# Low parts of x's own blocks in layer one: ten subtractions moved from GpSimd to VectorE

## The diff under test

Of the six pairs of layer one, five had the low parts of their own blocks written by GpSimd and the last one by VectorE. Now VectorE writes all six, at the same spot of the list, with the same two instructions for each pair. The semaphore of GpSimd's share goes, and the waits of TensorE go to VectorE's counter. Layer two is as it was, and so are the sum blocks, which GpSimd writes.

```diff
-    def raw_by_dve(layer, b, i):
-
-        return layer == 1 or (b, i) == (B - 1, HALF - 1)
-
-    def xr_n(layer, b, i):
-
-        return x_n(layer, b, i) - (NPAIR - 1 if raw_by_dve(layer, b, i) else 0)
...
             if what in ("turn_x", "turn_x2"):
-                return dve_xr, 2 * xr_n(*stage[1:])
+                return dve_xr, 2 * x_n(*stage[1:])
...
                     e.wait_ge(pool_xl, 2 * x_n(int(x >= NE), b, HALF - 1))
-                    for i in range(HALF):
-                        pair = (int(x >= NE), b, i)
-                        e.wait_ge(dve_xr if raw_by_dve(*pair) else pool_xr, 2 * xr_n(*pair))
+                    e.wait_ge(dve_xr, 2 * x_n(int(x >= NE), b, HALF - 1))
...
-                elif what == "lo_x" and n[3] == 0 and raw_by_dve(*n[0:3]):
+                elif what == "lo_x" and n[3] == 0:
                     lo_x(*n[0:3])
...
-                elif what == "lo_x" and n[3] == 0 and not raw_by_dve(*n[0:3]):
-                    _, b, i, _ = n
-                    a0, cut = xa_n(0, b, i), slice(i * P, (i + 1) * P)
-                    one, two = blocks(acc[:, b * QT + i, :]), blocks(acc[:, b * QT + HALF + i, :])
-                    e.wait_ge(act_x, a0 + 1)
-                    raw.tensor_tensor(x_lo[b][:, 0:2, :, cut].rearrange("p a c t -> p (a c) t"), one,
-                                      x_hi[b][:, 0:2, :, cut].rearrange("p a c t -> p (a c) t").bitcast(F32),
-                                      ALU.subtract).then_inc(pool_xr, 1)
-                    e.wait_ge(act_x, a0 + 2)
-                    raw.tensor_tensor(x_lo[b][:, 2, :, cut], two[:, 2:4, :], x_hi[b][:, 2, :, cut].bitcast(F32),
-                                      ALU.subtract).then_inc(pool_xr, 1)
```

More of the change, by code:

```diff
@@ L547, in build @@
         pool_sink, pool_pack = semaphore("pool_sink"), semaphore("pool_pack")
-        pool_x, pool_xr, pool_xl = semaphore("pool_x"), semaphore("pool_xr"), semaphore("pool_xl")
+        pool_x, pool_xl = semaphore("pool_x"), semaphore("pool_xl")
         pool_up, pool_dn = semaphore("pool_up"), semaphore("pool_dn")
```

## The computation

```python
a = softmax(masked(q @ k.T / sqrt(64)))          # 2 batches, 8 heads, 768 positions, window 128, 4 sinks
x = (a @ v) as 1536 tokens x 512
P = exp(x @ w_gate - max), normalised 8 times over rows and columns
out1 = sum over 8 experts e of P[:, e] * (relu(x @ w1[e]) @ w2[e])       # w1[e] 512x1024, w2[e] 1024x512
out  = relu(out1 @ w_in) ** 2 @ w_out                                     # w_in 512x2048, w_out 2048x512
```

## Baseline

| what | value |
|---|---|
| time, median of 3 | 1417.43 us (1417.23 to 1420.24) |
| the profiled execution, its own time | 1419.05 us |
| its span | 1417.0 us |
| granted TensorE clock, mean | 0.996 |
| TensorE busy | 1382.2 us (98%) |
| VectorE busy | 792.1 us (56%) |
| ScalarE busy | 516.6 us (36%) |
| GpSimd busy | 516.1 us (36%) |

### One profiled run, no edit

The page is one execution under the profiler, slowest core; times in us unless marked ns, Lnnn a source line. Parts: engine busy times, 40 slices in busy tenths (PEclk is TensorE's granted clock), DMA queues, the critical chain, the costliest instruction groups (busy, mean ns, idle before and its releaser), DMA issues.

```text
span 1417.0 us, 19442 instructions
## 1 busy us (share of the span) xinstructions
PE 1382.2 (98%) x7303; PEld 1217.7 (86%) x7303; DVE 792.1 (56%) x1506; ACT 516.6 (36%) x1152; POOL 516.1 (36%) x507
## 2 busy tenths in 40 slices
PE   6989999999999999999999999999999999999998
PEld 5667798898899899989999998898998988888887
DVE  4775366545555555555455555545554676665665
ACT  5675432333233333322333332233333454323221
POOL 5453432563233323422332343233323263433310
PEclk9999999999999999999999999999999999999999
DMA  6430010001011101110110011011000010100102
GB/s 138 98 81 19 31 45 30 31 30 46 30 31 42 33 31 31 45 31 30 32 44 31 30 37 39 30 31 45 31 31 30 16 45 30 46 30 30 31 1 89
DMA packets 72595, 55.92 MB, mean 39 GB/s; under 512 B 40240, under 2 KB 60720, under 8 KB 72496
## 3 DMA queue, kind: packets, MB, share of 16 engines
q1 hardware_dynamic: 72352, 54.62, 13.1%
q10 hardware_dynamic: 144, 0.00, 0.0%
HBM read 51.46 MB, written 3.15 MB: 39 GB/s over the span
## 4 chain that ended last, share of the span: by engine, by line
PE 90%; DVE 4%; issue 2%; ACT 2%; POOL 1%; DMA 1%; DVEq 0%; ACTq 0%; POOLq 0%
PE bank L862 45%; PE bank L841 39%; PE bank L737 1%; PE bank L711 1%; PE bank L746 1%; PE bank L770 1%; ACT hid_hi L1052 1%; DVE part L1226 1%; DVE part L1242 1%; DVE acc L1261 1%; PE bank L779 0%; ACT prob L1070 0%; POOL acc L1493 0%; DVE prob L1311 0%; DMA words<-in_n_sink 0%
## 5 line engine op out<-in xcount | busy, mean ns | idle before, releaser
L1258 DVE SCALAR_TENSOR_TENSOR acc<-bank,gate,acc 128x512 f32<-128x512 f32 x336 | 251.8, 750 | 280.3 <-PE bank L862 273.5
L862 PE MATMUL bank<-dn_hi,hid_hi 128*128 128x512 f32 x960 | 375.0, 391 | 7.9 <-DVE acc L1261 4.6
L862 PE MATMUL bank<-dn_hi,hid_lo 128*128 128x512 f32 x960 | 379.3, 395 | 0.0
L841 PE MATMUL bank<-x_hi,up_hi 128*128 128x384 f32 x1120 | 377.3, 337 | 1.7 <-ACT part L1029 1.2
L862 PE MATMUL bank<-dn_lo,hid_hi 128*128 128x512 f32 x960 | 378.0, 394 | 0.0
L841 PE MATMUL bank<-x_lo,up_hi 128*128 128x384 f32 x1120 | 376.1, 336 | 0.0
L841 PE MATMUL bank<-x_hi,up_lo 128*128 128x384 f32 x1120 | 374.8, 335 | 0.0
L841 PEld LDWEIGHTS bank<-x_hi,up_hi 128*128 128x128 f32 x1120 | 210.3, 188 | 18.5 <-ACT part L1029 4.5
L841 PEld LDWEIGHTS bank<-x_lo,up_hi 128*128 128x128 f32 x1120 | 210.3, 188 | 13.8
L862 PEld LDWEIGHTS bank<-dn_hi,hid_hi 128*128 128x128 f32 x960 | 180.4, 188 | 40.5 <-DVE acc L1261 8.4
L862 PEld LDWEIGHTS bank<-dn_hi,hid_lo 128*128 128x128 f32 x960 | 180.2, 188 | 38.1
(11 more groups left out here) (128 smaller groups left out, 1085.4 us busy)
## 6 DMA issues: line engine op xcount, KB each, us to landing
up_raw<-in_moe_w SPq DMA_DIRECT2D x32, 512.0 KB, 3.3
dn_raw<-in_moe_w SPq DMA_DIRECT2D x32, 512.0 KB, 3.6
up_raw<-in_moe_w_in SPq DMA_DIRECT2D x8, 512.0 KB, 3.6
dn_raw<-in_moe_w_out SPq DMA_DIRECT2D x8, 512.0 KB, 3.5
q_raw<-in_q SPq DMA_DIRECT2D x12, 256.0 KB, 3.9
k_raw<-in_k SPq DMA_DIRECT2D x12, 256.0 KB, 2.8
v_t<-in_v SPq DMA_DIRECT2D x12, 256.0 KB, 2.9
out<-acc SPq DMA_DIRECT2D x12, 256.0 KB, 2.0
```

The lines of the kernel that those rows point to most:

```text
L841: i = raw.matmul(dst[:, 0:N], w[:, a, c, :], moving[:, m, c, :], start=(first and c == 0 and p == 0), stop=(c == 1 and p == 2), skip_group ...
L862: ins = raw.matmul(bank[D_BANKS[d % 2]][:, :], hid[:, 2 * j + half, cut], w[:, j, :], start=(j == 0 and p == 0), stop=(j == 1 and p == 2))
L1258: raw.scalar_tensor_tensor(acc[:, T, :], src, gate[:, T, x:x + 1], acc[:, T, :], ALU.mult, ALU.add).then_inc(dve_y, 1)
```

## A guess before measuring

TensorE was taken to bound the program, with engines waiting in turn in the attention stage where the change acts. The terms 1.0 + 0.5 - 0.1 gave 1.4 us saved: 1416.0 us, range 1414.0 to 1418.2.

## Measured

Change in run time: -0.18%.

| | before | after |
|---|---|---|
| median of 20 | 1419.8 us (1416.92 to 1422.35) | 1416.8 us (1414.34 to 1419.28) |
| ratio of after to before | | 0.9982, 95% interval 0.9975 to 0.9989 |
| the profiled execution, span | 1417.0 us | 1415.4 us |
| TensorE busy | 1382.2 us | 1379.5 us |
| VectorE busy, GpSimd busy | 792.1, 516.1 us | 796.8, 506.3 us |

The change saves 2.6 us by the ratio (1.0 to 3.5 us). The kernel before came out at 1419.8 us in these runs, where the first three had given 1417.4: single executions of either kernel lie some 5 us apart, in good part because of TensorE's clock, as the experiments show.

The account below looks back on a forecast made before the run.

Parts of the forecast that it names:

- The direction, and the range of 1414.0 to 1418.2 us: Whole kernel: 1.4 us saved, to 1416.0 us; chance 0.77 of within 0.2%, 0.17 of faster, 0.06 of slower.
- GpSimd's pack comes late behind the subtractions and holds TensorE for 6.0 us: Attention stage: TensorE idles three times for the sink-column pack; without GpSimd's subtractions it is ready about 2 us sooner.
- Not all 6.0 us reach the end, since VectorE's copies come 1.1 us later: Attention stage: other chains end nearly as late, and VectorE has 1.1 us more in front of its copies.
- First pair: no gain, since ScalarE holds VectorE's next copy: First of three pack waits: ScalarE, not TensorE, holds VectorE's next copy, so the gain is nothing.
- Second pair: 1.0 us: Second pack wait: VectorE's 1.1 us fit in its 2.59 us idle for TensorE's transposes; copy about 1.0 us sooner.
- Fourth pair: 0.5 us: Third pack wait: next scores need a bank freed by VectorE's copy, so they come only 0.5 us sooner, not 2.
- Third pair 0.1 us slower, fifth nothing: No pack behind: scores 1.1 us later, idle time absorbs all but 0.1 us; fifth falls where TensorE is busy.

## Looking back

### Why the prediction was right in its range, and what it had wrong

The change saves 2.6 us (ratio 0.9982, 0.9975 to 0.9989), and the main cause is TensorE's clock. Before, TensorE stood idle for 2.0 us at each of three places until GpSimd, busy with the subtractions, had packed the sink columns; in the trace of before, two of the three waits were followed by about 3.4 us at 1.2 in place of 2.4 GHz, 1.7 us of work lost each time. Where the other executions had such stretches was not recorded, but over 35 executions before and 20 after the mean granted clock rose from 0.9958 to 0.9975, and TensorE's work lost by it, (1 - clock) x 1417 us, fell from 5.95 to 3.54 us, by 2.4 us; its waits from 50 to 160 us, compared in one trace of each, shrank by 1.0 us only. What shows that the clock is enough is the kernel before with GpSimd's order and all three late packs in place, in which TensorE spent 1.5 us of each wait on twelve transposes of the identity: it was as fast as the change (0.9982, 0.9969 to 0.9995), with a mean clock of 0.9982. The Trainium skill, "TensorE: Matmul & The Clock Gate", section "HAM oscillation — how this bites in real kernels", has it that idle gaps between bursts of products bring the half-rate clock back within a kernel. The traces agree that gaps do it, but where the page's example has waits of about 3 to 5 us, here waits of 1.9 to 2.0 us were followed by the lower clock in five cases of nine, and one of 1.4 and one of 1.0 us as well.

Point by point. The change moves five pairs; the first, second and fourth stand right ahead of a pack, and these are the three places where TensorE waited.

- *The direction, and the range of 1414.0 to 1418.2 us.* They held, with 1416.8 us, but that the foreseen 1416.0 us lies so near is luck. The saving of 1.4 us was about half of what it was. It was taken off 1417.4 us, the median of three executions before, where twenty gave 1419.8; taken off that, it would have ended at 1418.4 us, just outside the range. A start 2.4 us too low and a saving 1.6 us too small (by the medians, 3.0 us) all but cancelled.
- *GpSimd's pack comes late behind the subtractions and holds TensorE for 6.0 us.* Right. With the pack put ahead of the subtractions on GpSimd, and nothing moved, the kernel took 0.9971 of the time before; with only the three pairs ahead of a pack moved to VectorE, 0.9974.
- *Not all 6.0 us reach the end, since VectorE's copies come 1.1 us later.* Right: 5.4 us of waits for banks that these copies free appeared, and all waits from 50 to 160 us fell only from 11.2 to 10.2 us.
- *First pair: no gain, since ScalarE holds VectorE's next copy.* That copy indeed did not come sooner (62.97 against 62.91 us). But the tile in work there needs only TensorE to be finished, and its output came 0.5 us sooner (66.85 against 67.37 us). A chain that holds one tile was taken for one that holds all.
- *Second pair: 1.0 us.* VectorE's copy came 2.1 us sooner (73.67 against 75.80 us), 1.6 us beyond the lead it had. But a half-clock stretch followed here too. Before, it had lain on the transposes of k, the scores and the transposes of the probabilities; now it fell on the products with v, and the step to the next tile shrank by only 0.3 us, from 13.7 to 13.4 (before, then after):

```profile
77.89 1.15 PE L770 MATMUL bank<-pT,v_t 128*64 128x128 f32 x16
```

```profile
75.54 1.93 PE L762 MATMUL bank<-pT,v_t 128*64 128x128 f32 x16
```

  With the order swapped on GpSimd, where no such stretch followed, the step shrank by 1.9 us, to 11.8; so it did with only the three pairs moved.
- *Fourth pair: 0.5 us.* Well sized for the wait, which gave 0.7 us. The other 1.4 us in that trace are sixteen scores and transposes that no longer ran at half clock.
- *Third pair 0.1 us slower, fifth nothing.* Mis-sized. In the one trace of the change the third pair cost nothing, though TensorE had a new wait of 0.96 us. But with only these two pairs moved the kernel was slower, 1.0017 (1.0005 to 1.0028), and in its trace that wait was followed by half-clock scores and the step grew by 1.6 us. Without these two, the other three moved gave 1415.3 us in the mean where all five gave 1416.9: the change takes back 1.6 us of what it gives. The mean clock accounts for 1.2 of these 1.6 us (0.9984 against 0.9975), but for only 0.6 of the 2.0 us by which the two pairs alone are slower.

The step that failed is the sum itself, 1.0 + 0.5 - 0.1 us: it priced each wait by its own length and left out TensorE's clock, the largest term, 2.4 us. It could have been read in the profile of before: a granted clock of 0.88 from 70 to 84 and from 120 to 134 us, and eight scores in 2.18 us where 1.19 is usual.

Left open: why the same wait is followed by the lower clock in some executions and not in others. Moving the fourth pair alone changed nothing (1.0006, 0.9994 to 1.0019) though its own wait shrank, while moving the first and second alone gave 0.9975. That fits a stretch that comes at another wait instead, or lasts longer, as in the first one's trace (low from 73 to 81 us), but one trace does not show it for all. Open too is most of what the third and fifth pair cost by themselves.

### What to carry to other kernels

When TensorE bounds a kernel, price its idle waits twice: by their length, and by the stretch at half clock that may follow, which here was worth more. Look for a small instruction that another engine waits for behind large ones of its own queue; moving it ahead (0.9971) beat giving the large ones to a faster engine (0.9982), which made that engine's own small copies late. Where they are moved all the same, move only those that something waits behind: three of the five gave 0.9974. Where single executions differ by more than the change, take the mean granted clock of many executions beside the time; one trace of each kernel showed 1.6 us, and most of it at the fourth pair, whose move alone gave nothing.

### What the runs showed of the hardware

- The granted clock fell to half for stretches of about 3.4 us, in one trace 7 us, behind idle times of TensorE of 1.9 to 2.6 us. Counted from 50 us on over the eight traces, idle times of 1.93 to 2.02 us were followed by it five times out of nine (never at the first of the three places, always at the second), those of 1.36 to 1.58 us once in nine, the 0.96 us once in two, the 2.58 us ahead of the first products of `hid_hi` seven times in eight. None of 0.7 to 0.92 us was, nor the one of 1.29 us.
- The recorded clock misses the start: at 17 us of the kernel before, eight scores took 1.23 us in place of the later 0.72 under a recorded 1.00.
- Keeping TensorE busy with transposes whose output nobody reads (3 x 1.47 us) made the kernel 0.18% faster.
- The scatter of the kernel before, 1416.5 to 1422.4 us, goes with its mean clock: the 14 executions with a clock of 0.995 took 1421.3 us in the mean, the 7 with 0.997 took 1416.9. The clock's 0.002 are 2.8 of these 4.4 us of work; what the rest is, no run shows.
